# Adding 1e-9 to the softmax row sums with VectorE's tensor_reduce in place of tensor_scalar

**Trace summary.** The page is one execution under the profiler, slowest core; times in us unless marked ns, Lnnn a source line. Parts: engine busy times, 40 slices in busy tenths (PEclk is TensorE's granted clock), DMA queues, the critical chain, the costliest instruction groups (busy, mean ns, idle before and its releaser), DMA issues.

```text
span 956.7 us, 19985 instructions
## 1 busy us (share of the span) xinstructions
PE 930.1 (97%) x6400; PEld 828.1 (87%) x6400; DVE 522.2 (55%) x1177; ACT 430.8 (45%) x826; POOL 495.3 (52%) x777
## 2 busy tenths in 40 slices
PE   5999999999999999999999999999999999999998
PEld 5777777777777699999999999999999888888886
DVE  5999999998998555333332323232344644444443
ACT  4777777777777544323232323232334423222221
POOL 7888887878875477333333333333383333333330
PEclk9999999999999999999999999999999999999999
DMA  5434434444333100000000001010033111111101
GB/s 145 118 97 136 133 107 122 119 128 135 100 116 100 43 8 26 26 26 25 27 25 26 25 0 49 0 47 24 1 112 110 55 47 46 44 44 44 44 23 34
DMA packets 62646, 60.67 MB, mean 63 GB/s; under 512 B 13328, under 2 KB 54288, under 8 KB 62608
## 3 DMA queue, kind: packets, MB, share of 16 engines
q1 hardware_dynamic: 51152, 46.02, 17.5%
q10 hardware_dynamic: 11456, 14.16, 4.4%
HBM read 36.18 MB, written 14.16 MB: 53 GB/s over the span
## 4 chain that ended last, share of the span: by engine, by line
PE 88%; issue 4%; DVE 4%; ACT 3%; ACTq 1%; DMA 0%; POOL 0%; SPq 0%; POOLq 0%; DVEq 0%
PE rows_ps L1177 21%; PE rows_ps L1233 10%; PE rows_ps L1129 7%; PE bank_d L1112 7%; PE turn_a L1092 6%; PE turn_a L1197 5%; PE turn_b L1197 5%; PE bank_d L1197 5%; PE bank_c L1197 5%; PE bank_d L1255 5%; PE bank_c L1255 5%; PE bank_c L1080 2%; DVE row_max L668 2%; ACT probs L864 2%; PE turn_b L1097 1%
## 5 line engine op out<-in xcount | busy, mean ns | idle before, releaser
L430 POOL TENSOR_TENSOR act_l<-gate,act_h 128x288 fp32r<-128x288 f32 x128 | 103.2, 806 | 224.1 <-ACT act_h L955 224.1
L735 DVE TENSOR_TENSOR gate<-rows_ps,half_relu 128x288 f32<-128x288 f32 x128 | 58.6, 458 | 264.2 <-ACT half_relu L951 262.3
L1177 PE MATMUL rows_ps<-x_h,wi_h 128*128 128x288 f32 x512 | 151.7, 296 | 0.0
L1177 PE MATMUL rows_ps<-x_h,wi_l 128*128 128x288 f32 x512 | 151.2, 295 | 0.0
L1177 PE MATMUL rows_ps<-x_l,wi_h 128*128 128x288 f32 x512 | 150.5, 294 | 0.0
L864 ACT ACTIVATE probs<-rows_ps,row_max 128x576 f32<-128x576 f32 x144 | 107.0, 743 | 49.3 <-DVE row_max L668 41.5
L674 DVE SCALAR_TENSOR_TENSOR probs<-rows_ps,thresh,probs 128x576 f32<-128x576 f32 x144 | 117.6, 817 | 21.0 <-ACT probs L864 20.6
L955 ACT ACTIVATE act_h<-gate 128x288 fp32r<-128x288 f32 x128 | 56.9, 445 | 154.0 <-PE bank_d L1197 89.8
L1129 PE MATMUL rows_ps<-k_t,q_t 128*128 128x288 f32 x640 | 117.6, 317 | 3.3 <-DVE q_t L656 1.8
L951 ACT ACTIVATE half_relu<-rows_ps,halves 128x288 f32<-128x288 f32 x128 | 64.0, 500 | 119.0 <-PE rows_ps L1177 118.8
L668 DVE TENSOR_REDUCE row_max<-rows_ps 128x1 f32<-128x576 f32 x144 | 106.2, 740 | 6.7 <-PE rows_ps L1129 6.4
(11 more groups left out here) (137 smaller groups left out, 2102.4 us busy)
## 6 DMA issues: line engine op xcount, KB each, us to landing
q_t<-q_t SPq DMA_DIRECT2D x30, 320.0 KB, 4.4
stage<-in_moe_w_in SPq DMA_DIRECT2D x24, 256.0 KB, 3.0
x_raw<-x_scratch SPq DMA_DIRECT2D x8, 576.0 KB, 4.0
x_scratch<-x_sb ACTq DMA_DIRECT2D x8, 576.0 KB, 3.4
q_raw<-in_q SPq DMA_DIRECT2D x16, 256.0 KB, 2.7
k_raw<-in_k SPq DMA_DIRECT2D x16, 256.0 KB, 2.6
v_raw<-in_v SPq DMA_DIRECT2D x16, 256.0 KB, 2.7
wo_raw<-in_moe_w_out SPq DMA_DIRECT2D x8, 512.0 KB, 4.1
```

The costliest lines, as they stand in the source:

```text
L430: pool.tensor_tensor(dst, src, rounded.bitcast(F32), ALU.subtract).then_inc(done, 1)
L1177: ins = pe.matmul(rows_ps[:, 0, m % 2, 0:CH], w[:, t, P * f:P * f + P], x[:, e, t, :], start=(i == 0), stop=(i == len(jobs) - 1))
```

**Timings so far.**

| | us |
|---|---|
| time, median of 3 runs (lowest to highest) | 957.68 (957.15 to 959.07) |
| the profiled execution's own time | 958.46 |
| span of the profiled execution | 956.7 |
| TensorE busy (matmul) | 930.1 (97%) |
| VectorE busy | 522.2 (55%) |
| GpSimd busy | 495.3 (52%) |
| ScalarE busy | 430.8 (45%) |

**Task.**

```python
# q, k, v: (4, 8, 576, 64) float32
scores = scale * np.matmul(q, k.transpose(0, 1, 3, 2))
thresh = np.max(scores, axis=-1, keepdims=True) - tau
scores = np.where(scores >= thresh, scores, -1000000000.0)
scores = scores - np.max(scores, axis=-1, keepdims=True)
attn = np.exp(scores)
attn = attn / (np.sum(attn, axis=-1, keepdims=True) + 1e-09)
return np.matmul(attn, v)
...
# then x @ w_in, gate, @ w_out (2304 x 512 x 2048) and x @ w2_in, softmax gate,
# layer norm, @ w2_out (2304 x 512 x 1024)
```

**Change tried.** Each row sum gets a neighbour in SBUF that is set to 1e-9 once at the start. The mask writes its sum beside it, and the pair is summed by a tensor_reduce along the last axis, where before a tensor_scalar added the constant. All five engines' lists stay in the same order; the start waits for one more memset (PADS is the count of these fills).

```diff
-        row_sum = place(att, "row_sum", [P, BODY])
+        row_sum = place(att, "row_sum", [P, BODY, 2])
...
-        PADS = 5
+        PADS = 6
...
+            dve.memset(row_sum[:, :, 1], 1e-9).then_inc(pads_zeroed, 1)
...
                 dve.scalar_tensor_tensor(out=prob(m), in0=scores(m), scalar=thresh[:, c:c + 1], in1=prob(m),
                                          op0=ALU.is_ge, op1=ALU.mult,
-                                         accum_out=row_sum[:, c:c + 1]).then_inc(masked, 1)
+                                         accum_out=row_sum[:, c:c + 1, 0]).then_inc(masked, 1)
...
                 need(dve, masked, BODY, d, m + 2)
-                dve.tensor_scalar(row_sum_eps[:, c:c + 2], row_sum[:, c:c + 2], 1e-9, None, ALU.add)\
-                    .then_inc(eps_added, 1)
+                dve.tensor_reduce(row_sum_eps[:, c:c + 2], row_sum[:, c:c + 2, :], AX.X, ALU.add).then_inc(eps_added, 1)
```

**Predicted.** The prediction took VectorE's loop to bound attention, with GpSimd as the floor. Of some 27 us freed over 72 pairs of tiles, six tenths, 16 to 17 us, were to return: 941 us, range 932 to 951.

**Outcome.** Change in run time: -0.54%.

| | before | after |
|---|---|---|
| median of 5 runs (lowest to highest), us | 957.86 (957.15 to 959.07) | 953.14 (952.39 to 953.85) |
| ratio, 95% interval | | 0.9946 (0.9934 to 0.9958) |
| span of the profiled execution, us | 956.7 | 952.0 |
| TensorE, VectorE, GpSimd busy, us | 930.1, 522.2, 495.3 | 928.8, 501.0, 495.3 |

The kernel became faster by 4.7 us, a quarter of the 16.7 us that were forecast and outside the range. The profile gives VectorE 21.2 us less busy time, so the mechanism worked and most of what it freed went nowhere.

The account below looks back on a forecast made before the run.

Parts of the forecast that it names:

- The small add is blocked by GpSimd and the reduce isn't: Attention, adding 1e-9 to two row sums: about 155 ns work, rest blocking by GpSimd; 560 ns would fall to about 150.
- VectorE has 24.6 us less to do between 50 and 310 us: Attention: 410 ns freed in each of 60 pairs of tiles, 24.6 us; some 27 us over all 72.
- TensorE's 97.58 of 100 us contains stalls, so it has slack: Attention, 100 to 200 us: TensorE's busy 97.58 us has modelled ends containing stalls, so it was taken to have slack.
- Six tenths of the freed time come back: Whole kernel: of some 27 us freed on VectorE, six tenths were to return, 16 to 17 us.
- a floor at GpSimd: Attention: GpSimd, 82% busy, was to leave a floor of about 0.82 of the pace before the change.
- The add stands on the loop of maximum, exponential, mask and score: Attention: the add stands directly ahead of the next row maximum in VectorE's order, so it lies on this loop.

**Why the prediction was wrong.**

The main cause of the measured 4.7 us: TensorE's own work already filled almost all of the attention stage before the change, so that VectorE's freed time could do little more than shorten a wait that TensorE has once in 18 tiles (a body of the loop), for a copy by ScalarE. That wait fell from 1.20 to 0.67 us and a body from 38.75 to 38.10 us. With three fifths of TensorE's product with v left out of both kernels, the same change was worth 23.9 us.

- *The small add is blocked by GpSimd and the reduce isn't: right.* The forecast was 560 ns falling to about 150; it fell to 147, and all 72 reduces took 145 to 158 ns while GpSimd was busy 82.55 of 100 us. Before, 57 of the 72 adds took over 0.2 us, and every one of them ended within 0.03 us of the end of a GpSimd instruction; after, 64 reduces ran beside a GpSimd instruction and were not held. With the paired layout but tensor_scalar kept, the adds took 157 to 917 ns and the kernel 958.37 us, the time of before: the operation does it. The Trainium skill, "SBUF — State Buffer", section "Who interferes with whom", says that tensor_reduce never contends with GpSimd on trn2, and the trace agrees with its 145 to 158 ns.
- *VectorE has 24.6 us less to do between 50 and 310 us: right.* 33.6 us of small adds became 9.0, and over all 72 adds 38.5 us became 10.6, where some 27 us were forecast to be freed.
- *TensorE's 97.58 of 100 us contains stalls, so it has slack: wrong, and this is the step that failed.* The row was put aside because ends of matmuls are modelled. It was nearly honest. Between 50 and 310 us TensorE waited 8.4 us for ScalarE's copy by the trace, in seven places, and after the change 4.7 us; the stalls that the change can have removed from inside its busy time come to 1.3 us (930.1 to 928.8 us busy, with the same matmuls). Leaving three fifths of TensorE's product with v out of the changed kernel made it 25.5 us faster, so TensorE's work is what held the changed kernel's time. The reading to make was that an engine at 97.58 leaves 2.4% of the stage, and that another engine can't give back much more than that, whatever it sheds.
- *Six tenths of the freed time come back: wrong.* This share was not worked out from a wait of TensorE's; it was a guess between VectorE's freed time and a floor at GpSimd, which was the wrong engine. Less than two tenths came back, 4.7 of 27.9 us over all 72 adds. Most of the rest became waiting for scores: VectorE's idle time before the maximum rose from 1.8 to 19.0 us.
- *The add stands on the loop of maximum, exponential, mask and score: right, but this loop was not the only limit.* With TensorE made lighter the loop sets the pace, and there the change shortened a body from 38.01 to 34.66 us. With TensorE's full work a score is seldom late for its mask: TensorE's waits for the mask total 0.2 us between 50 and 310 us, before and after. Where the add reaches TensorE is another chain: maximum, exponential, then the copy of the transposed block (p_t) that stands behind the exponential in ScalarE's list, then the next transpose. With the reduce in only the one slot of nine ahead of that place, the kernel took 955.23 us against 958.4; with the reduce in only the eight others, 953.79, where VectorE made up for the one blocked add out of a wait for scores. Either way a body did not fall under the 38.10 us of the full change: the gain was limited by TensorE's work and what is left of its wait, and not by how many adds are freed.
- *Before the change two limits nearly tied, which the forecast did not consider.* VectorE's loop with its blocked adds needed 38.01 us per body with the lighter TensorE, and the changed kernel takes 38.10 with TensorE's full work. Two limits a quarter of a per cent apart are hard to tell from one in a profile, and lifting one uncovers the other at once. In the changed kernel two further reduces per slot, 7.3 us of VectorE's busy time, left the time at 953.68 us.

What stays open is the last 0.67 us of TensorE's wait per body. The chain there runs through ScalarE's copies and the exponential; that their order holds it is read from the chain, and no run changed that order.

**What to carry to other kernels.**

Before counting freed time as gained, look at what the engine with the highest busy share of that stage waits for: the waits that it has, here 8.4 us in 260, bound what a change on any other engine can return, but for stalls that its busy time may hide (up to 1.3 us here). A busy share that may contain modelled time is to be tested against that engine's waits, not set aside. To learn whether an engine has slack, give it more work or take work from its partner: a change that is worth 4.7 us beside a full TensorE and 23.9 beside a lighter one has freed its engine well, beside another one that is just as close to its limit.

**What was not expected of the hardware.**

An add of two values per partition that takes 157 ns at its shortest took up to 942 ns on VectorE while GpSimd worked, and a stride of two in its input changed nothing (157 to 917 ns). The Trainium skill, "VectorE: DVE Perf Modes", section "What auto-detection actually checks", names as conditions of the mode that uses both ports a single source and a destination in SBUF whose outermost dimensions are even or equal; a stride is not among them. The trace with the strided input agrees: 59 of its 72 adds took over 0.2 us.

Reduces of this size in a row cost VectorE less than their duration: 144 more of 147 ns raised its busy time by 7.3 us and not by 21.

Two small shifts have no explanation here: with the change the reciprocal behind the add takes 154 ns in the median instead of 149, and the maximum 751 ns in the mean instead of 739, although neither was edited.
